# No barrier between sorting and experts, w3 transposed by the host, and four x^T copies on VectorE

## The chip, the cores and the metric

One Trainium2 chip, one of its cores; the kernel runs as one program on that core. The metric is device time in microseconds (us) of one execution; the kernel before took 1210.99 us (median of 3 runs, 1210.58 to 1211.58).

## The reference

All data are float32. Three parts follow each other.

- Attention for 4 batches of 8 heads, 576 positions, head width 64: scores `q k^T / 8`, those below the row's maximum less `tau` are masked, softmax, times `v`. The result is `x`, 2304 tokens by 512.
- A mixture of 8 experts: `logits = x @ w_gate`, plus `log1p(exp(x @ w_noise)) * noise`; each token takes its two best experts with softmaxed weights, and an expert computes `relu(x @ w1[e]) @ w2[e]` (512 to 1024 to 512).
- A gated layer on the mixture's output: `(((x @ w1) * (x @ w2)) @ w3) @ w_out`, with `w3` 1024 by 1024 and `w_out` 1024 by 512.

## The kernel before

The kernel has three stages, each written as a block with one instruction list for every engine. At the end of a block all engines meet at a barrier, and the next block begins behind it. Where full precision is needed, a float32 matrix is split into a rounded part (`hi`, type fp32r, made by ScalarE) and the rest (`lo`, made by VectorE or GpSimd as raw minus `hi`), and TensorE adds three products, hi by hi, hi by lo and lo by hi.

**Attention** (`attention`, the first 320 us) writes x to DRAM. Beside it SyncE loads `w3`, in its natural layout, and `w_out` into SBUF (L230, L232), and at its end the first four tiles of x (L249).

**Sorting** (`routing`) works on 18 tiles of 128 tokens, in a loop over n. In step n TensorE transposes x tile n (L736, four 128x128 transposes), transposes a quarter of a column block of `w3` (L727, for n below 16), and multiplies x^T of tile n-1 by the gate matrix (L744). ScalarE copies x^T out of PSUM (L802), makes the `hi` part of the transposed w3 piece out of PSUM (L806), and in every odd step the `hi` part of a row block of `w_out` (L810). VectorE copies the logits (L829) and makes w3's `lo` part (L834). GpSimd makes `w_out`'s `lo` part (L708). Two PSUM banks and two SBUF buffers hold x^T, two banks the logits.

Behind this loop TensorE runs the product w34 = w3 @ w_out, 64 steps of three matmuls (L766), so that the gated layer needs one matrix less. VectorE computes beside it the two best experts of each token (L853 to L888), waits for a rank matmul that stands behind 24 of the 64 steps (L784, L785), computes the slot of each token (L897 to L939), and builds 36 one-hot pairs (L945, L946), which TensorE multiplies (L774), two of them and one step of the product in turn. A slot belongs to a unit of 624 tokens of one expert, and one unit has 5 blocks of up to 128 rows. When the units are known, SyncE loads w1 and w2 of the first unit's expert (L679). ScalarE copies the eight finished row blocks of w34 out of PSUM (L822), and SyncE stores them (L683). When the slots are known (L954), GpSimd gathers the five row blocks of the first unit out of DRAM (L715, an indirect DMA each).

**Experts and gated layer** (`dense`) begin behind the barrier. TensorE transposes the five gathered blocks (L1169). ScalarE splits w1 (`e_w_hi`, L1265, four pieces of 128x1024) and the transposed rows (L1269) in turn, VectorE makes the `lo` parts in the same alternation, three of w1 (L1368) and five of x (L1362), and GpSimd makes the fourth of w1 (L1120). Then a loop over units runs: first products (L1189), second products (L1201), scatter of the results. Behind it come six chunks of the gated layer (L1237, L1251). In the trace `k_raw` and `k_w_raw` are buffers of several uses (x tiles, x^T, w34 on their way; raw w1 and w2), `r_w_nat` is w3 as loaded, and `e_x_rows` the gathered rows.

## Time and profile before

| | before |
|---|---|
| median of 3 runs | 1210.99 us |
| the profiled execution's own time | 1210.36 us |
| its span, first to last instruction | 1208.6 us |
| TensorE busy, of the span | 1163.4 us (96%) |
| VectorE, ScalarE, GpSimd busy | 462.9, 496.7, 467.3 us |
| mean granted TensorE clock | 0.985 |

The span is what the trace covers, and the execution's time is 1.8 us longer. A busy TensorE is a TensorE with matmuls in its pipeline. PEclk is the clock that it was granted: 1.00 is the level of 2.4 GHz, 0.50 that of 1.2 GHz. The span in 40 slices of 30 us:

```profile
PE   5999999999899799999999999999959999999998
PEclk9999999999999899999999999999979999999999
```

The digits are tenths. Slice 14 (393 to 423 us) is the one where sorting ends and the experts begin.

### The profile page before, as it was taken

The page shows a single profiled execution, that of the slowest core. Times are in us where ns is not written, and L with a number is a line of the kernel's source. Part 1 is how long each engine was busy: PE and PEld are TensorE (multiplying, and loading weights), DVE is VectorE, ACT ScalarE, POOL GpSimd, SP SyncE. Part 2 cuts the span into 40 slices and gives each one's busy share as a digit, 9 for nine tenths or more (in the row PEclk, how much of TensorE's full clock was granted, in tenths as well). Part 3 has the DMA queues.
Part 4 walks back from the last instruction along what each step waited for, and adds up shares of the span by engine and source line. Part 5 has one row for each costly group of instructions (what it writes and reads, how often), then busy time and mean ns, then how long its engine had stood idle before and what let it go on. Part 6 is the DMA issues. An engine that isn't in the chain of part 4 may idle for free.

```text
span 1208.6 us, 20525 instructions
## 1 busy us (share of the span) xinstructions
PE 1163.4 (96%) x6960; PEld 999.7 (83%) x6960; DVE 462.9 (38%) x1006; ACT 496.7 (41%) x951; POOL 467.3 (39%) x544
## 2 busy tenths in 40 slices
PE   5999999999899799999999999999959999999998
PEld 4677677676697598989898998989859999898997
DVE  6777777777356421212121211212123131231211
ACT  4677676766551242334333333333342122231211
POOL 4766667664120244546464645555441000000000
PEclk9999999999999899999999999999979999999999
DMA  5332433421423534333333242324230201112000
GB/s 176 107 129 99 140 120 130 140 84 51 131 73 122 200 121 167 101 131 113 117 116 130 100 141 87 138 95 129 95 121 1 79 12 67 41 37 78 9 18 27
DMA packets 57234, 120.11 MB, mean 99 GB/s; under 512 B 10032, under 2 KB 18224, under 8 KB 57200
## 3 DMA queue, kind: packets, MB, share of 16 engines
q1 hardware_dynamic: 50400, 97.64, 23.7%
q0 software_dynamic: 6800, 22.03, 5.6%
q8 instruction: 20, 0.33, 0.1%
q14 instruction: 14, 0.11, 0.0%
HBM read 97.89 MB, written 21.76 MB: 99 GB/s over the span
## 4 chain that ended last, share of the span: by engine, by line
PE 64%; DVE 1%; DMA 1%; ACT 0%; issue 0%; SPq 0%; POOLq 0%; DVEq 0%; ACTq 0%
PE ps L1189 18%; PE ps L1201 18%; PE ps L1237 17%; PE ps L1251 8%; PE ps L1169 2%; PE ps L1212 1%; DMA k_w_raw<-y_scratch 0%; DVE e_w_lo L1368 0%; DMA y_scratch<-e_y_sb,e_dest 0%; DVE e_xT_lo L1362 0%; DVE k_w_raw L1389 0%; DVE e_xT_lo L1395 0%; SPq L1086 0%; ACT e_w_hi L1265 0%; ACT k_w_raw L1311 0%
## 5 line engine op out<-in xcount | busy, mean ns | idle before, releaser
L1120 POOL TENSOR_TENSOR e_w_lo<-k_w_raw,e_w_hi 128x512 fp32r<-128x512 f32 (+1 forms) x97 | 160.2, 1667 | 70.3 <-ACT e_w_hi L1265 69.4
L1189 PE MATMUL ps<-e_xT_hi,e_w_hi 128*128 128x312 f32 x512 | 157.8, 308 | 0.2 <-issue 0.2
L1189 PE MATMUL ps<-e_xT_lo,e_w_hi 128*128 128x312 f32 x512 | 157.4, 307 | 0.0
L1189 PE MATMUL ps<-e_xT_hi,e_w_lo 128*128 128x312 f32 x512 | 157.3, 307 | 0.0
L1377 DVE SCALAR_TENSOR_TENSOR e_hT_lo<-ps,e_hT_hi 128x312 fp32r<-128x312 f32 x128 | 61.8, 483 | 195.9 <-ACT e_hT_hi L1286 195.9
L504 DVE TENSOR_REDUCE neg_max<-ps 128x1 f32<-128x576 f32 x144 | 109.0, 757 | 63.6 <-PE ps L330 59.3
L1237 PE MATMUL ps<-e_xT_hi,e_w_hi 128*128 128x384 f32 x384 | 129.2, 337 | 1.6 <-DVE e_xT_lo L1395 1.6
L1237 PE MATMUL ps<-e_xT_hi,e_w_lo 128*128 128x384 f32 x384 | 129.0, 336 | 0.0
L1237 PE MATMUL ps<-e_xT_lo,e_w_hi 128*128 128x384 f32 x384 | 129.0, 336 | 0.0
L1201 PE MATMUL ps<-e_w_hi,e_hT_hi 128*128 128x512 f32 (+1 forms) x320 | 128.5, 402 | 0.0
L1201 PE MATMUL ps<-e_w_hi,e_hT_lo 128*128 128x512 f32 (+1 forms) x320 | 125.2, 391 | 0.0
L1201 PE MATMUL ps<-e_w_lo,e_hT_hi 128*128 128x512 f32 (+1 forms) x320 | 124.6, 389 | 0.0
L515 DVE SCALAR_TENSOR_TENSOR prob<-ps,thr,expo 128x576 f32<-128x576 f32 x144 | 116.1, 806 | 1.2 <-ACT expo L446 0.6
L1286 ACT ACTIVATE e_hT_hi<-ps 128x312 fp32r<-128x312 f32 x128 | 55.2, 431 | 132.1 <-PE ps L1189 132.1
L463 ACT ACTIVATE pT<-ps 128x512 f32<-128x512 f32 x144 | 86.1, 598 | 50.4 <-PE ps L354 46.1
L446 ACT ACTIVATE expo<-ps,neg_max 128x576 f32<-128x576 f32 x144 | 105.7, 735 | 0.0
L1189 PEld LDWEIGHTS ps<-e_xT_hi,e_w_hi 128*128 128x128 f32 x512 | 97.4, 190 | 1.0 <-issue 0.6
L1189 PEld LDWEIGHTS ps<-e_xT_lo,e_w_hi 128*128 128x128 f32 x512 | 97.2, 190 | 0.3
L1189 PEld LDWEIGHTS ps<-e_xT_hi,e_w_lo 128*128 128x128 f32 x512 | 97.2, 190 | 0.0
L1362 DVE TENSOR_TENSOR e_xT_lo<-ps,e_xT_hi 128x512 fp32r<-128x512 f32 x45 | 31.1, 691 | 169.8 <-ACT e_xT_hi L1269 168.8
L330 PE MATMUL ps<-k_hi,q_st 128*128 128x288 f32 x256 | 85.0, 347 | 10.6 <-DVE q_st L574 10.1
L1409 DVE TENSOR_TENSOR e_y_sb<-ps,e_y_sb 128x384 f32<-128x384 f32 x48 | 26.8, 558 | 175.8 <-PE ps L1237 175.8
(206 smaller groups left out, 2326.7 us busy)
## 6 DMA issues: line engine op xcount, KB each, us to landing
k_w_raw<-in_moe_w SPq DMA_DIRECT2D x18, 2048.0 KB, 8.4
a_q_raw<-in_q SPq DMA_DIRECT2D x15, 640.0 KB, 4.5
a_k_raw<-in_k SPq DMA_DIRECT2D x15, 576.0 KB, 5.6
k_w_raw<-y_scratch SPq DMA_DIRECT2D x10, 768.0 KB, 5.5
v_sb<-in_v SPq DMA_DIRECT2D x16, 352.0 KB, 2.8
k_raw<-x_scratch SPq DMA_DIRECT2D x18, 256.0 KB, 2.7
out<-e_x_rows SPq DMA_DIRECT2D x18, 256.0 KB, 2.0
x_scratch<-e_x_rows SPq DMA_DIRECT2D x16, 256.0 KB, 2.3
```

What stands on the lines that cost most here:

```text
L330: last = nc.tensor.matmul(slot(t)[:, half, :], q_st[par][:, t % 2, cols], kT[par][:, t % 2, a:b], start=(r == 0), stop=(r == 1))
L446: nc.scalar.activation(expo[(par + t) % 2][:].rearrange("p (a c) -> p a c", a=2), slot(t), ACT.Exp, bias=neg_max[:, s:s + 1], scale=1.0).t ...
L463: nc.scalar.activation(dst, src, ACT.Copy).then_inc(main_copied, 1)
L504: nc.vector.tensor_reduce(out=neg_max[:, s:s + 1], in_=slot(t), op=ALU.max, axis=mybir.AxisListType.XY, negate=True).then_inc(max_done, 1)
L515: nc.vector.scalar_tensor_tensor(out=prob[unit_slot(par, t)][:, a:a + SEQ].rearrange("p (a c) -> p a c", a=2), in0=slot(t), scalar=thr[:, ...
L1120: nc.gpsimd.tensor_tensor(lo[:, c, :], raw[:, c, :], as_f32(hi[:, c, :]), ALU.subtract).then_inc(lo_sem, 1)
L1189: last = nc.tensor.matmul(ps[:, 2 * (f % 2) + half, 0:HALF], w[:, c, f * P:(f + 1) * P], x[:, c, cols], start=(c == 0 and r == 0), stop=(c ...
L1201: last = nc.tensor.matmul(ps[0:rows_of(b), 4 + b % 2, :], h[:, f, b * P:b * P + rows_of(b)], w[:, f, :], start=(f == 0 and r == 0), stop=( ...
L1237: last = nc.tensor.matmul(ps[:, 2 * i + f % 2, 0:GW], w, x[:, k, :], start=(k == 0 and r == 0), stop=(k == DC - 1 and r == 2))
L1251: last = nc.tensor.matmul(ps[:, 4 + t % 2, :], g[:, f, t * P:(t + 1) * P], w, start=(f == 0 and r == 0), stop=(f == FC - 1 and r == 2))
L1286: nc.scalar.activation(hT_hi[:, f, half * HALF:(half + 1) * HALF], ps[:, 2 * (f % 2) + half, 0:HALF], ACT.Relu).then_inc(hT_hi_done, 1)
L1377: nc.vector.scalar_tensor_tensor(out=hT_lo[:, f, cols], in0=ps[:, 2 * (f % 2) + half, 0:HALF], scalar=0.0, in1=as_f32(hT_hi[:, f, cols]), ...
```

## The change

Two changes stand in one kernel.

1. `routing` and `dense` no longer open a block each. Each returns its five instruction lists, and one block runs the sorting list and then the expert list of every engine, with no barrier between them. The first unit's w1 is now split inside the sorting stage: ScalarE makes its four `hi` pieces behind the sixth of the eight w34 copies, GpSimd makes the fourth `lo` piece ahead of the gathers, and VectorE makes the other three behind the slots, ahead of the first `lo` part of x. `w1_hi` and `w1_lo` get memory of their own, which no tile of the sorting stage uses, so that they can be written while the sort runs.
2. The host passes `w3` transposed. The w3 transposes on TensorE are gone, and ScalarE and VectorE make w3's `hi` and `lo` from SBUF (`w3T_raw`) and not from PSUM. Of the 18 copies of x^T out of PSUM, those of tiles 2, 6, 10 and 14 are made by VectorE; two semaphores count the copies, one for each engine.

The barrier between attention and sorting stays. The diff, without the lines whose indentation alone changes:

```diff
-        @block.tensor   (routing)
-            def transpose_w3(n):
-                jc, i0 = n // 2, 4 * (n % 2)
-                if n >= 2:
-                    pe.wait_ge(w3_lo, n - 1)
-                for a in range(4):
-                    last = nc.tensor.transpose(ps[:, 6 + n % 2, a * P:(a + 1) * P],
-                                               w3_nat[:, i0 + a, jc * P:(jc + 1) * P], ident[:])
-                last.then_inc(w3T_done, 1)
+    def on_dve(n):
+        return n % 4 == 2
+    def copied(n):
+        before = sum(on_dve(i) == on_dve(n) for i in range(n))
+        return (xT_by_dve if on_dve(n) else xT_by_act), before + 1
...
                 if n >= 2:
-                    pe.wait_ge(xT_copied, n - 1)
+                pe.wait_ge(*copied(n - 2))
...
-                pe.wait_ge(xT_copied, n + 1)
+            pe.wait_ge(*copied(n))
...
-                if n < NT3:
-                    transpose_w3(n)
...   (routing, ScalarE)
+            if not on_dve(n):
                 act.wait_ge(xT_done, n + 1)
...
-                    act.wait_ge(w3T_done, n + 1)
-                    nc.scalar.activation(w3T_hi[:, jc, i0 * P:(i0 + 4) * P], ps[:, 6 + n % 2, :], ACT.Copy)
+                nc.scalar.activation(w3T_hi[:, jc, cols], w3T_raw[:, jc, cols], ACT.Copy).then_inc(w3_hi, 1)
...   (behind the w34 copy of row block i)
+            if i == FC - 3:
+                act.wait_ge(keep.w1_loaded, 16)
+                for c in range(DC):
+                    nc.scalar.activation(keep.w1_hi[:, c, :], keep.w1_raw[:, c, :], ACT.Copy)
+                        .then_inc(keep.w1_hi_done, 1)
...   (routing, VectorE)
+            if on_dve(n):
+                dve.wait_ge(xT_done, n + 1)
+                nc.vector.tensor_copy(xT[n % 2], ps[:, n % 2, :]...).then_inc(xT_by_dve, 1)
...
-                    nc.vector.tensor_tensor(w3T_lo[:, jc, cols], ps[:, 6 + n % 2, :], as_f32(w3T_hi[:, jc, cols]),
+                nc.vector.tensor_tensor(w3T_lo[:, jc, cols], w3T_raw[:, jc, cols], as_f32(w3T_hi[:, jc, cols]),
...   (routing, GpSimd, ahead of the wait for the slots and the gathers)
+        pool.wait_ge(keep.w1_hi_done, DC)
+        nc.gpsimd.tensor_tensor(keep.w1_lo[:, DC - 1, :], keep.w1_raw[:, DC - 1, :],
+                                as_f32(keep.w1_hi[:, DC - 1, :]), ALU.subtract).then_inc(keep.w1_lo_done, 1)
...   (dense, GpSimd and ScalarE)
-            low(0, DC - 1, w1_raw, w1_hi, w1_lo, w1_hi_done, w1_lo_done, DC)
-            act.wait_ge(w1_loaded, 16)
-                if b < DC:
-                    split_hi(0, b, w1_raw, w1_hi, w1_hi_done)
...   (dense, VectorE)
-            for b in range(BLK):
-                if b < DC - 1:
-                    dve.wait_ge(w1_hi_done, b + 1)
+        for c in range(DC - 1):
+            dve.wait_ge(w1_hi_done, c + 1)
...   (build and lay_out)
+            with ExitStack() as early:
+                route = routing(nc, ps, ident, keep, Mem(nc, early), m, x_dram, w34_dram, ...)
+            with ExitStack() as late:
+                apply = dense(nc, ps, ident, keep, Mem(nc, late), m, x_dram, ..., out)
+                block = late.enter_context(nc.Block())
+                @block.tensor
+                def _(pe):
+                    route[2](pe)
+                    apply[2](pe)
...   (the same for the other four engines)
+    out["moe2_w3"] = inputs["moe2_w3"].T
```

On TensorE the step of the first loop shrinks. Before, from the step of tile 2 on (`k_raw` is the x tile, `r_w_nat` is w3, `r_wr` the gate matrix):

```order
L736 MATMUL ps<-ident,k_raw 128x128 x4
L727 MATMUL ps<-ident,r_w_nat 128x128 x4
L744 MATMUL ps<-r_wr,k_raw 128x96 x4
L736 MATMUL ps<-ident,k_raw 128x128 x4
L727 MATMUL ps<-ident,r_w_nat 128x128 x4
L744 MATMUL ps<-r_wr,k_raw 128x96 x4
```

and now, from the step of tile 2 on:

```order
L729 MATMUL ps<-ident,k_raw 128x128 x4
L737 MATMUL ps<-r_wr,k_raw 128x96 x4
L729 MATMUL ps<-ident,k_raw 128x128 x4
L737 MATMUL ps<-r_wr,k_raw 128x96 x4
L729 MATMUL ps<-ident,k_raw 128x128 x4
```

The group in the middle of each step is gone, and nothing else moved between the steps.

On GpSimd, around the gathers of the first unit (`e_w_lo` is the `lo` part of w1), before:

```order
L708 TENSOR_TENSOR r_wo_lo<-k_w_raw,r_wo_hi 128x512 x8
L712 COPY e_rows<-k_slot_token 128x5
L715 DMA e_x_rows<-x_scratch,e_rows 128x512 x5
L595 UNCONDITIONAL_BRANCH
L1104 UNCONDITIONAL_BRANCH
L1120 TENSOR_TENSOR e_w_lo<-k_w_raw,e_w_hi 128x1024
```

and now:

```order
L709 TENSOR_TENSOR r_wo_lo<-k_w_raw,r_wo_hi 128x512 x8
L713 TENSOR_TENSOR e_w_lo<-k_w_raw,e_w_hi 128x1024
L716 COPY e_rows<-k_slot_token 128x5
L719 DMA e_x_rows<-x_scratch,e_rows 128x512 x5
L1043 TENSOR_LOAD k_n_units
```

The subtraction for w1 moved from behind the barrier to a place ahead of the gathers, and so beside VectorE's one-hots.

## Rows read from the trace of the kernel before

**Rows 1.** Waits, 318 to 430 us: engine line waited for: us in total, times, longest.

```profile
DVE r_cum L897 <- PE ps L785: 6.2, 1, 6.2
```

**Rows 2.** Timeline, first loop: start us, us, engine line op, out<-in, xcount [idle before <-releaser].

```profile
326.83 0.60 PE L727 MATMUL ps<-ident,r_w_nat 128*128 128x128 f32 x4
...
327.27 1.03 PE L744 MATMUL ps<-r_wr,k_raw 128*128 128x96 f32 x8
...
328.14 0.60 PE L736 MATMUL ps<-ident,k_raw 128*128 128x128 f32 x4
328.34 0.17 DVE L829 COPY r_logit<-ps 128x16 f32<-128x16 f32 x1 [0.97 <-PE ps L744]
...
352.52 0.48 PE L766 MATMUL ps<-r_wo_hi,r_w3T_hi 128*128 128x512 f32 x1
```

**Rows 3.** Timeline, 868 to 902 us, ScalarE and VectorE on the same shapes.

```profile
869.75 0.69 DVE L1362 TENSOR_TENSOR e_xT_lo<-ps,e_xT_hi 128x512 fp32r<-128x512 f32 x1 [5.24 <-ACT e_xT_hi L1269]
881.62 2.50 DVE L1422 TENSOR_TENSOR e_w_lo<-k_w_raw,e_w_hi 128x512 fp32r<-128x512 f32 x4 [5.27 <-ACT e_w_hi L1336]
897.35 4.27 ACT L1352 ACTIVATE e_hT_hi<-k_raw 128x512 fp32r<-128x512 f32 x8
```

**Rows 4.** Timeline, end of the one-hots, and the kinds that move beside them.

```profile
392.66 0.60 ACT L822 ACTIVATE k_raw<-ps 128x512 f32<-128x512 f32 x1 [8.52 <-PE ps L766]
399.00 0.28 DVE L945 TENSOR_SCALAR r_oh_lo<-r_iota_lo,r_slot_lo 128x128 f32<-128x128 f32 x1
400.44 0.58 PE L774 MATMUL ps<-r_oh_blk,r_oh_lo 128*128 128x96 f32 x4
419.32 2.36 POOL L1120 TENSOR_TENSOR e_w_lo<-k_w_raw,e_w_hi 128x1024 fp32r<-128x1024 f32 x1 [10.19 <-ACT e_w_hi L1265]
```

**Rows 5.** Timeline, 907 to 912 us, GpSimd beside VectorE.

```profile
907.38 1.50 DVE L1400 TENSOR_TENSOR g_gT_lo<-e_y_sb,e_hT_lo 128x384 fp32r<-128x384 f32 x1
911.53 0.55 DVE L1400 TENSOR_TENSOR g_gT_lo<-e_y_sb,e_hT_lo 128x384 fp32r<-128x384 f32 x1
...
908.43 2.85 POOL L1157 TENSOR_TENSOR e_xT_hi<-k_raw,e_hT_hi 128x512 fp32r<-128x512 f32 x2
```

**Rows 6.** DMA issues at 408.2, 381.3 and 382.4 us: xcount, KB, us to landing.

```profile
e_x_rows<-x_scratch,e_rows POOLq DMA_INDIRECT x1, 4.7
...
k_w_raw<-in_moe_w SPq DMA_DIRECT2D x1, 2048.0 KB, 7.7
...
k_w_raw<-in_moe_w SPq DMA_DIRECT2D x1, 2048.0 KB, 12.7
```

**Rows 7.** Timeline, from the slots to the first expert product.

```profile
402.34 0.26 POOL L712 COPY e_rows<-k_slot_token 128x5 int32<-128x5 int32 x1 [51.48 <-DVE k_slot_token L954]
...
408.18 0.95 POOL L715 DMA_INDIRECT e_x_rows<-x_scratch,e_rows  x1 [0.30 <-issue]
413.46 1.94 PE L1169 MATMUL ps<-ident,e_x_rows 128*128 128x128 f32 x8 [6.26 <-PEq L595]
...
420.03 1.09 PE L1169 MATMUL ps<-ident,e_x_rows 128*128 128x128 f32 x4 [0.64 <-DVE e_xT_lo L1362]
...
421.35 0.60 PE L1189 MATMUL ps<-e_xT_hi,e_w_hi 128*128 128x312 f32 x1 [0.23 <-issue]
```

**Rows 8.** Windows: us, then PE, PEld, DVE, ACT, POOL busy (x), PEclk, DMA share, GB/s.

```profile
407.00:409.00 2.00, 0.20 (x1) 0.00 (x0) 0.00 (x0) 0.60 (x1) 1.70 (x2) 1.00 0.71 176
...
411.00:413.00 2.00, 0.00 (x0) 0.00 (x0) 0.00 (x0) 0.00 (x0) 0.00 (x0) 0.84 0.37 125
...
423.00:425.00 2.00, 2.00 (x9) 2.00 (x9) 0.00 (x0) 0.15 (x1) 1.70 (x2) 0.50 0.66 102
...
427.00:429.00 2.00, 2.00 (x16) 2.00 (x16) 0.48 (x1) 1.08 (x3) 1.68 (x3) 1.00 1.02 420
```

**Rows 9.** Timeline, GpSimd's scatter issue, alone and beside four subtractions of VectorE.

```profile
876.05 0.99 POOL L1136 DMA_INDIRECT y_scratch<-e_y_sb,e_dest  x1 [2.49 <-ACT e_y_sb L1298]
882.01 1.11 POOL L1136 DMA_INDIRECT y_scratch<-e_y_sb,e_dest  x1 [4.97 <-ACT e_y_sb L1298]
```

More of the change, by code:

```diff
@@ new lines, in routing @@
+    OH = 4
+    rev = m.sb("r_rev", [P, TT, NE])
+    rows_before = m.sb("r_rows_before", [P, P])
+    ones = m.sb("r_ones", [P, P])
+    iota_lo = m.sb("r_iota_lo", [P, P])
+    iota_u = m.sb("r_iota_u", [P, NU, NE])
+    dest1 = [m.sb(f"r_dest1_{i}", [P, TT]) for i in range(2)]
+    spare, val, tmp = keep.spare, keep.val, keep.tmp
+    work = [m.sb(f"r_work{i}", [P, TT, NE]) for i in range(6)]
+    small = [m.sb(f"r_small{i}", [P, TT]) for i in range(6)]
+    hot = [m.sb(f"r_hot{i}", [P, TT, NE]) for i in range(2)]
@@ new lines, in routing @@
+    both = m.sb("r_both", [P, TT, NE])
+    pad = 16
+    cum = [m.sb(f"r_cum{i}", [P, pad + TT, NE]) for i in range(2)]
+    ucum = [m.sb(f"r_ucum{i}", [P, 4 + NE]) for i in range(2)]
+    units = m.sb("r_units", [P, NE])
+    ubase = m.sb("r_ubase", [P, NE])
+    uwork = m.sb("r_uwork", [P, NU, NE])
+    urow = m.sb("r_urow", [P, NU])
+    slot_lo = [m.sb(f"r_slot_lo{i}", [P, TT]) for i in range(2)]
+    slot_blk = [m.sb(f"r_slot_blk{i}", [P, TT]) for i in range(2)]
+    itmp = m.sb("r_itmp", [P, TT], I32)
@@ L799, in _, with scalar @@
+    def scalar(act):
+        for n in range(TT):
+            if not on_dve(n):
                 act.wait_ge(xT_done, n + 1)
@@ new lines, in gpsimd, with copy_gates @@
+            pool.sem_inc(y_free, 1)
+        for b in range(BLK):
+            wait_alone(pool, gathered[b], n * 16 + 16, keep.passed)
+        def copy_gates(c, first=False):
+            if not first:
+                wait_alone(pool, mixed, GT * c, keep.passed)
+            for i in range(2):
+                nc.gpsimd.tensor_copy(gates[i][:], keep.gate[i][:, bass.ds(GT * c, GT)]).then_inc(gates_ready, 1)
+        copy_gates(0, True)
+        for k, c in enumerate(ODD):
+            pool.wait_ge(g_w2_hi_done, FC // 2 + k + 1)
+            nc.gpsimd.tensor_tensor(w2_lo[:, c, :], w2_raw[:, c, :], as_f32(w2_hi[:, c, :]), ALU.subtract)\
+                .then_inc(g_w2_lo_rest, 1)
@@ L1434 @@
+    return sync, gpsimd, tensor, scalar, vector
 class Keep:
```

1396 lines of the change are left out of this document (685 added, 711 removed).

## The prediction

> **What bounds the kernel now.** I read the timeline first, in the two stretches that the change touches, then the waits and the DMA issues there, then the clock by windows. Over the whole span TensorE is busy 96%, and behind the first expert product nothing is edited, so what is gained must come ahead of 421.35 us, and it stays gained if all later work simply starts earlier.
>
> The first loop of the sorting stage is bound by TensorE. In [rows 2] its transposes of w3 start at 326.83, the gate product at 327.27 and the next x transposes at 328.14, and none of them has idle time before it: 0.44 us for each group of four transposes and 0.87 for a gate product, 1.74 us a step. The product of w3 follows at 352.52, right behind the loop.
>
> The middle, from 352.52 to the slots, is a chain over both engines. VectorE waits 6.2 us for the rank matmul [rows 1], which stands behind 24 steps of the product, and from there VectorE's slots and then the alternation of one-hots and product steps set the pace. Its length starts at the first product and not at the logits, and so it moves as a block with the end of the first loop.
>
> The gap is between the last sorting product (TensorE is busy for 0.20 us of 407 to 409, rows 8, so it ends at 407.2) and the first expert product at 421.35. What the barrier costs in it is less than it looks. TensorE waits 6.26 us for the barrier's release at 413.46 [rows 7], but the fifth gather is issued at 408.18 and lands 4.7 us later, at 412.9 [rows 6, 7]. The release came 0.5 us behind that landing, so a kernel without barrier would have to wait for it too, with its fifth block at least. What really stands in the open is the time behind the release: 413.46 to 421.35, 7.9 us, in which five transposes alternate with the splits of w1 and x on ScalarE and VectorE.
>
> **The change part by part**, against the profiled execution's own 1210.36 us, which is 0.63 below the median of the runs.
>
> *w3 transposes removed.* 16 groups by 0.44 us = 7.0 us off an engine that has no idle time in this loop. What is late next? ScalarE now reads the w3 piece from SBUF: 4.27 us for eight of that shape [rows 3], 0.53 each, so 24 such (16 of w3, 8 of w_out) and 12 x^T copies at no more than the 0.60 of a w34 copy of that shape [rows 4] are 19.9 us, under the 16 x 1.31 = 21 us of TensorE. VectorE takes 0.63 us for a subtraction from SBUF (2.50 for four, rows 3) and 0.69 for one of 128x512 out of PSUM [rows 3], 16 x 0.63 + 4 x 0.69 + 17 x 0.17 = 15.7 us, also under it. Both stay hidden, with 1 to 5 us to spare.
>
> *Four x^T copies on VectorE.* They wait in VectorE's order behind the logits of the tile before. In [rows 2] VectorE starts on the logits at 328.34, 0.20 us after TensorE turned to the next transposes at 328.14. The x^T copy comes 0.09 later and, priced as the 0.69 of the PSUM subtraction of the same size [rows 3], ends 0.98 behind that turn, and with some 0.12 for the signal the gate product of this tile can begin at 1.10, where the transposes would have let it begin at 0.44. Stall: 0.66 us, four times, 2.7 us. Bounds: 0 (if ScalarE would have been as late) and 4 x 1.3 (if w3's subtraction is in front as well). I take 2.7, by the rows named. Net for the loop: 7.0 - 2.7 = 4.3 us earlier.
>
> *Split of w1 inside the sort.* Its load is issued at 381.3 and lands 7.7 us later [rows 6], at 389.0, and ScalarE comes to it behind the sixth w34 copy, 392.66 + 0.60 [rows 4]. Four pieces of 128x1024, twice 0.53 each, end near 397.5; the seventh w34 copy is due only behind eight more steps of the product, each in turn with two one-hots, so this costs ScalarE nothing. If the load landed after 393.3, each us more would push the split by one.
> GpSimd's subtraction, 2.36 us [rows 4], then runs from 397.5 to 399.9, beside VectorE's last one-hots (the last pair begins at 399.00). Does it disturb them? In [rows 5] a subtraction on VectorE with both inputs in SBUF took 1.50 us beside GpSimd's subtractions and 0.55 without them, and ended 0.45 behind the start of GpSimd's next one at 908.43; GpSimd's pair there took 2.85. So one waits out the other's whole instruction. If the one-hots are held like this, the last three start at 399.9 and, at some 0.45 us each (an estimate: the 0.28 of one half, rows 4, and a second half of like size, less their overlap), are there at 401.2, where the last TensorE group on them began at 400.44 [rows 4]: the alternation ends about 1.0 us later, counting the signal. Bounds 0 and 2.4, the whole instruction. I take 1.0.
> The Trainium skill (SBUF — State Buffer, "Who interferes with whom") says that VectorE and GpSimd share one pair of ports, which whoever starts first holds for its whole instruction, and that copies and tensor_scalar in a two-port mode are held as well as operations with two SBUF inputs. The trace agrees for the latter (1.50 against 0.55); no row shows it for the one-hots. By the rule the sum has the 1.0, without it 0.
>
> *The gap.* Now the slots lead to gathers without change (402.34 to 408.18 + 4.7 = 412.9, in old times), while VectorE makes its three parts of w1 (3 x 1.2, twice the 0.63 above, done before 408) and is then free for x, and ScalarE is free once the last w34 copy is made, its 0.60 in 407 to 409 [rows 8]. Blocks 0 to 3 are transposed as they land, beside the later gathers. Behind 412.9 stand only the fifth block's transposes and the step to the product, 420.03 to 421.35 = 1.32 us at the low clock [rows 7], with 0.1 of signal: 414.3 instead of 421.35, 7.0 us. The `lo` part of the fifth block is needed for the second half of the first column block only, behind twelve matmuls. The gathers now have VectorE's subtractions beside them. The nearest row is GpSimd's scatter at 882.01 beside four subtractions, 1.11 us instead of 0.99 [rows 9]; three gathers by 0.12 make 0.3 us, bounds 0 and 3.6 (three held subtractions of 1.2).
> The store of w34 and its reloading move ahead of the barrier's old place; the reload cannot start until the last store, issued behind that copy, has landed, when the last gather is already under way, so I cost it at nothing. Loads of the second unit start some 8 us earlier and are due 27 us later: nothing.
>
> *The clock.* It was whole in 407 to 409, fell while TensorE was idle (0.84 in 411 to 413), stood at half in 423 to 425 and was whole again in 427 to 429 [rows 8], and 2 us then held 16 matmuls instead of 9, those cut by the edges counted. I take the same loss after the change, since TensorE is nearly idle from 407.2 to 413 there too: five short groups.
>
> **Sum.** 4.3 - 1.0 + 7.0 - 0.3 = 10.0 us. 1210.36 - 10.0 = 1200.4 by the profiled execution; with the 0.6 of the median 1201.0.
>
> **The rivals.**
> - *The clock stays up.* For it: two of the five transposes follow directly on the last product and the others come every 1.3 to 2 us. Against: in the gap before it fell within 5 us, and the five groups fill a third of the time at best. From 421.35 to some 426 the work is at half clock, so whole clock would save about 2 us of it, and half of the last transposes' 1.09: 2.5 us, 1198.5.
> - *VectorE becomes the bound of the first loop.* For it: its subtractions now have two SBUF inputs, and GpSimd's `w_out` subtractions (half of the 2.36, 1.2 us, in every second step) run beside them, which [rows 5] shows to be exclusive. Four steps would take 4 x 0.63 + 4 x 0.17 + 0.69 + 2 x 1.2 = 6.3 us, instead of the 5.9 of TensorE with its stall; the loop then gains 16 x 1.74 - 4 x 6.3 = 2.6 instead of 4.3: 1202.7. Against: not all of GpSimd's time falls on a subtraction.
> - *The gathers starve.* If VectorE's subtractions hold GpSimd's gathers for their full length, 3.6 instead of 0.3: 1204.3. The same page of the Trainium skill tells of descriptors for GpSimd's DMAs that wait for VectorE's two-port operations, but a subtraction of two tensors is, by its inference, not among them. [Rows 9] speaks against it with 0.12.
> - *The whole gap goes*, as one expects of a removed barrier. From 407.2 to 421.35 less one transposition, 13 us, and 4.3 before: 1193.7. It would need blocks that have landed by 407.2; the fifth lands at 412.9.
> - *Slower.* GpSimd's gathers now stand behind its w1 subtraction, and that behind a load. They follow slots that are ready at 402.3 [rows 7]; so every us by which the load lands later than 402.3 - 2.4 - 4.2 = 395.7 delays all of the first unit by one. The forecast's gain, and the 1.0 that the one-hots then no longer cost, is used up 11 us later, at 406.7, or 25 us after the issue at 381.3. Its neighbour, queued behind it, took 12.7 [rows 6], and it took 7.7. With 30 us it would be 1216.
>
> **How the numbers follow.** Forecast 0.62, clock 0.14, VectorE bound 0.12, starving 0.06, whole gap 0.03, the late load 0.02, and 0.01 that nothing measurable changes. The forecast's own range is 1199 to 1203 from the bounds of the stall and the one-hots; the range for 8 in 10 takes in the clock, and the VectorE bound and starving together with the upper bound of the one-hots: 1197 to 1204.6. A measurement of this kernel can tell about 0.2% or 2.4 us from no change. All cases but the last two are below 1208.6: faster 0.97, within 0.2% 0.01, slower 0.02.
>
> **What would show it.** The first product of w3 near 348.2 (now 352.52), with gaps of about 0.7 us on TensorE before four gate products; the steps between at 1.3 us. One-hots that last 2 us beside GpSimd's subtraction, and the copy of the slots about 3.3 us earlier than now. Blocks 0 to 3 transposed before the last gather has landed, the fifth right behind its landing, and the first expert product near 411.4. Wrong would be: the first expert product waiting for a part of w1 or for VectorE, a w1 load that lands after 395, or later stages that are longer than now by more than 0.5 us.

## The result, and the profile after

The changed kernel takes 1201.74 us (median of 4 runs, 1200.45 to 1201.95), against 1210.78 us for the kernel before beside it (4 runs, 1209.73 to 1211.58). The ratio is 0.9923 with a 95% interval of 0.9910 to 0.9937: 9.0 us faster. 1201.0 was predicted, as 10.0 us off the 1210.99 of the kernel before. The profiled execution took 1201.82 us over a span of 1200.1, against 1210.36 and 1208.6 before, so the two traces have 8.5 us between them.

The page of the kernel after, busy time and slices:

```profile
PE 1157.8 (96%) x6896; PEld 992.3 (83%) x6896; DVE 469.0 (39%) x1010; ACT 494.6 (41%) x947; POOL 470.9 (39%) x544
...
PE   5999999999899899999999999999959999999998
```

TensorE is busy for 5.6 us less than before, with 64 matmuls fewer (the transposes of w3), and idle for 2.9 us less. Slice 14 (390 to 420 us) has gone from 7 to 8 tenths. No engine came near a new bound: VectorE has 469.0 us against 462.9, GpSimd 470.9 against 467.3.

What became of each stretch, in starts read from the timelines of the two kernels:

| stretch | before | after | difference | predicted |
|---|---|---|---|---|
| start of the first loop | 320.51 | 320.23 | -0.28 | 0 |
| loop start to first product of w3 | 32.01 | 29.17 | -2.84 | -4.3 |
| first product to the copy of the slots | 49.82 | 50.62 | +0.80 | +1.0 |
| slots to first expert product | 19.01 | 12.46 | -6.55 | -7.0 + 0.3 |
| first expert product to that of the second unit | 59.28 | 58.29 | -0.99 | 0 |
| from there to the first gated product | 415.71 | 416.82 | +1.11 | 0 |
| to the end of the span | 312.26 | 312.51 | +0.25 | 0 |
| sum | | | -8.50 | -10.0 |

**The first loop.** Timeline of the kernel after, TensorE at its start (columns as in [rows 2]):

```profile
320.23 1.94 PE L729 MATMUL ps<-ident,k_raw 128*128 128x128 f32 x8 [2.71 <-PEq L100]
...
323.82 1.06 PE L729 MATMUL ps<-ident,k_raw 128*128 128x128 f32 x4
...
326.19 0.60 PE L729 MATMUL ps<-ident,k_raw 128*128 128x128 f32 x4
327.22 1.13 PE L737 MATMUL ps<-r_wr,k_raw 128*128 128x96 f32 x8 [0.42 <-DVE k_raw L827]
328.18 0.60 PE L729 MATMUL ps<-ident,k_raw 128*128 128x128 f32 x4
328.62 0.47 PE L737 MATMUL ps<-r_wr,k_raw 128*128 128x96 f32 x3
```

From 326.19 on this is what was priced. The transposes of a tile whose copy is VectorE's are followed by a gap that ends with VectorE's copy (0.42 us beside the modelled end of the matmuls; the next product begins 1.03 us behind the start of the transposes instead of 0.44, and the step lasts 1.99 us, 326.19 to 328.18). The other steps last 1.30 us, so a stall costs 0.69. The waits of 318 to 420 us (engine, line, for whom, total, times, longest) list these stalls, and with them the wait for the ranks, which is the 6.2 us that it was in [rows 1]:

```profile
DVE r_cum L895 <- PE ps L776: 6.2, 1, 6.2
...
PE ps L737 <- DVE k_raw L827: 1.7, 4, 0.4
```

The rows before 326 are what was not priced. The transposes at 323.82 take 1.06 us and not 0.60: TensorE was still at its low level, and in [rows 2], at the same place, it was not. Windows of the two kernels, before first, then after (us, PE, PEld, DVE, ACT, POOL busy, PEclk, DMA share, GB/s):

```profile
323.00:324.00 1.00, 1.00 (x9) 1.00 (x7) 0.69 (x1) 0.69 (x3) 0.00 (x0) 0.70 0.73 250
324.00:325.00 1.00, 1.00 (x12) 1.00 (x11) 0.14 (x2) 1.00 (x2) 0.00 (x0) 1.00 0.43 145
```

```profile
325.00:326.00 1.00, 1.00 (x7) 1.00 (x7) 0.90 (x1) 0.00 (x0) 0.35 (x1) 0.50 0.20 39
326.00:327.00 1.00, 0.79 (x7) 0.55 (x6) 0.61 (x2) 0.17 (x1) 0.00 (x0) 0.99 0.75 234
```

The level rose at about 323.6 us in the kernel before and at 326.0 in the changed one.

**The one-hots.** Timeline of the kernel after, VectorE, GpSimd and ScalarE at the end of the sort:

```profile
389.92 3.89 ACT L818 ACTIVATE e_w_hi<-k_w_raw 128x1024 fp32r<-128x1024 f32 x4
...
393.89 2.39 POOL L713 TENSOR_TENSOR e_w_lo<-k_w_raw,e_w_hi 128x1024 fp32r<-128x1024 f32 x1 [45.89 <-ACT e_w_hi L818]
...
394.17 2.20 DVE L943 TENSOR_SCALAR r_oh_lo<-r_iota_lo,r_slot_lo 128x128 f32<-128x128 f32 x1 [0.18 <-PE ps L765]
...
400.02 0.26 POOL L716 COPY e_rows<-k_slot_token 128x5 int32<-128x5 int32 x1 [3.74 <-DVE k_slot_token L952]
```

ScalarE's four copies for w1 are at 389.92, GpSimd's subtraction begins at 393.89, and the one-hot that comes 0.28 us behind it takes 2.20 us instead of 0.28 and ends 0.09 behind GpSimd. The slots are copied at 400.02.

**The gap.** Timeline of the kernel after, from the first gather to the first expert product:

```profile
400.59 1.21 POOL L719 DMA_INDIRECT e_x_rows<-x_scratch,e_rows  x1 [0.30 <-POOL e_rows L716]
...
401.09 3.50 DVE L1352 TENSOR_TENSOR e_w_lo<-k_w_raw,e_w_hi 128x1024 fp32r<-128x1024 f32 x3
...
403.45 1.96 POOL L719 DMA_INDIRECT e_x_rows<-x_scratch,e_rows  x1 [0.30 <-issue]
...
406.96 0.95 POOL L719 DMA_INDIRECT e_x_rows<-x_scratch,e_rows  x1 [0.30 <-issue]
...
410.53 1.97 PE L1159 MATMUL ps<-ident,e_x_rows 128*128 128x128 f32 x8 [1.02 <-DMA e_x_rows<-x_scratch,e_rows]
...
412.48 0.60 PE L1179 MATMUL ps<-e_xT_hi,e_w_hi 128*128 128x312 f32 x1
```

The five gathers are GpSimd's line 719. The second takes 1.04 us and the third 1.96, where in the kernel before each behind the first takes 0.95 (the fifth is in [rows 7]). Both begin while VectorE's three subtractions run (401.09 to 404.59), and the third ends 0.82 us behind them. The fifth begins 6.37 us behind the first instead of 5.27. It lands 4.2 us later, at 411.16, TensorE is by then in the transposes of the fourth block (the row at 410.53 holds those of both), and the first expert product follows 1.32 us behind the landing. So the product now waits for the last gather, as forecast.

### The profile page after: what moved, and what is told of

The parts are those of the page before. It is cut to its first block, busy times and chain, and to the rows that moved or that the text cites. A ratio compares the mean times of both kernels' runs of the same rounds, so it can differ in the third digit from the quotient of the medians.

```text
span 1200.1 us, 20382 instructions
## 1 busy us (share of the span) xinstructions
PE 1157.8 (96%) x6896; PEld 992.3 (83%) x6896; DVE 469.0 (39%) x1010; ACT 494.6 (41%) x947; POOL 470.9 (39%) x544
## 4 chain that ended last, share of the span: by engine, by line
PE 69%; DVE 2%; DMA 1%; issue 0%; POOL 0%; ACT 0%; SPq 0%; POOLq 0%; DVEq 0%
PE ps L1179 18%; PE ps L1191 18%; PE ps L1227 17%; PE ps L1241 8%; PE ps L757 2%; PE ps L1159 2%; PE ps L737 2%; PE ps L765 1%; PE ps L1202 1%; PE ps L729 1%; DMA e_x_rows<-x_scratch,e_rows 0%; DMA k_w_raw<-y_scratch 0%; POOL e_x_rows L719 0%; DMA y_scratch<-e_y_sb,e_dest 0%; DVE k_raw L827 0%
```

## The experiments

Twelve kernels ran, in four groups. The kernels of a group share runs of the kernel before, whose medians were 1210.62, 1210.50, 1210.52 and 1210.59 us. The interval of a ratio reaches some 0.0015 to either side, which is 1.8 us. Smaller differences between changed kernels are therefore read from the traces, at the place of the edit, and the medians are given beside them.

### One part alone, and the other

The barrier's part alone: the first loop transposes w3 on TensorE and copies with ScalarE, as before; the diff against the changed kernel puts these lines back:

```
-        return n % 4 == 2
+        return False
+            if n < NT3:
+                transpose_w3(n)
-    out["moe2_w3"] = inputs["moe2_w3"].T
```

> One part of the change alone: no barrier, w1 split early, store and reload of w34 ahead; the first loop is as in the kernel before (w3 transposed on TensorE, all x^T copies on ScalarE). Theory: the two parts meet nowhere and add up, so this one gains what the trace shows between the first product and the first gated product: gap 6.55, less 0.80 for the one-hots that wait for GpSimd, plus or minus 0.3 for the later units and the clock: 5.5 to 6.0 us below before, near 1205.0 us. Rival: the gap's gain depends on the first loop (the w1 load of 7.7 us lands in time only because of the order of DMAs there), and it comes out more than 1 us away from this.

Measured 1205.33 us (1204.19 to 1205.82), ratio 0.9952 (0.9938 to 0.9965): 5.3 us. In its trace slots to first expert product takes 12.53 us (403.58 to 416.11) and the one-hot 2.17, as in the changed kernel. So what the gap gives does not depend on the first loop.

The w3 part alone, in the kernel before; barrier, w1 and w34 are untouched:

```
-                if n < NT3:
-                    transpose_w3(n)
+                if on_dve(n):                      # n % 4 == 2; ScalarE skips these
+                    dve.wait_ge(xT_done, n + 1)
+                    nc.vector.tensor_copy(xT[n % 2], ps[:, n % 2, :]...).then_inc(xT_by_dve, 1)
+    out["moe2_w3"] = inputs["moe2_w3"].T
```

> The other part alone: w3 comes transposed from the host, VectorE makes four of the x^T copies, and the barrier with all that lies around it is as before. Theory read from the changed kernel's trace: the loop gives 2.8 us and not the 4.3 of my prediction, since the clock is at half level over its first three tiles and the kernel before had already got through that time; 1207.8 us. Rival, by my prediction's own sum: the loop gives 4.3 us, 1206.4. Second rival: the 3.3 us by which the loop ends earlier disappear in the middle (ranks and slots wait for something else when it starts earlier): less than 2 us, above 1208.8.

Measured 1206.95 us (1205.88 to 1207.78), ratio 0.9967 (0.9955 to 0.9979): 3.7 us, between theory and rival. The two parts give 5.3 + 3.7 = 9.0 us, what both together gave, though each is known to some 1.5 us only. The loop took 29.35 us in its trace (320.56 to 349.91), 29.17 in the changed kernel, and here too the clock was low until 326.7. That trace could not decide between "the loop gives 2.8" and "the loop gives 4.3 and the clock took 1.4"; the next one did.

### The changed kernel once more: when does the clock rise?

> The changed kernel unchanged, for two readings. First the moment at which the clock rises in the first loop. Theory: it is not set by the kernel's loop; six profiled executions so far had the low level for 3.2 (before), 4.8, 5.8, 5.9, 5.8 and 5.2 us behind the loop's first transpose, and each us of it costs half a us until the first product of the w34 stage: 32.01 us with 3.2 and 32.79 with 4.8 for the loop with w3's transposes. So this one again has between 3 and 6 us, and its distance to the first product is 26.3 us plus half of that, within 0.2. Rival: without w3's transposes the clock always stays low for 5 us and more, and 1.4 us of the expected gain is lost by the change itself. Second, the time: 1201.7, as before, within 0.5.

Measured 1201.76 us (1199.83 to 1203.05), ratio 0.9928 (0.9914 to 0.9941). Its profiled execution was the one of 1199.83, and its window at the start of the loop is:

```profile
323.00:324.00 1.00, 1.00 (x9) 1.00 (x9) 0.29 (x3) 1.00 (x3) 0.01 (x1) 0.76 0.96 328
```

Same kernel, but the level rose at 323.5, 3.3 us behind the loop's start instead of 5.8, and the first product came after 28.00 us instead of 29.17. With it stand these, each from one execution:

| kernel | clock rises after, us | loop start to first product, us |
|---|---|---|
| w3 transposed by TensorE: before | 3.1 | 32.01 |
| the same, 960 bytes shifted (below) | 3.1 | 32.01 |
| the same, without barrier | 4.7 | 32.79 |
| w3 by the host: changed kernel, again | 3.3 | 28.00 |
| the same, w1 piece behind the gathers (below) | 5.1 | 28.85 |
| the same, first execution | 5.8 | 29.17 |
| the same, w3 part alone | 6.2 | 29.35 |

(The rise is worked out from the window in which PEclk lies between 0.50 and 1.00.) Each us at the low level costs half a us, in both loops. At a like moment the loop with w3 by the host is 32.01 - 28.00 = 4.0 us shorter, 4.1 with the 0.2 us that its clock was later; 4.3 was forecast. So some 1.3 of the 1.46 us that seemed to be missing between the two profiles is the clock's, in one execution of each, and the rest is the price. One kernel shows an early and a late rise, so w3 from the host does not force the late one. Whether it makes it more frequent is not shown: of the eleven traces of kernels with w3 by the host two rise after 3.3 and 4.1 us and nine after 5.0 to 6.5, of the three with the transposes two after 3.1 and one after 4.7. What sets the moment was not looked for.

### No copies on VectorE

```
-        return n % 4 == 2
+        return False
```

> The changed kernel, but ScalarE makes all 18 copies of x^T; nothing else differs. Theory (my prediction's step): each of the four copies on VectorE stops TensorE for about 0.6 us, because VectorE comes to it only behind the logits of the tile before. Without them a cycle of four tiles lasts 4 x 1.31 = 5.2 us instead of 5.9, and the kernel is some 2.4 us faster than the changed one: 1199.3 us. Rival: ScalarE, with 16 x^T copies of about 0.5 and 24 weight copies of 0.52 (20.5 us for the loop against TensorE's 21), becomes the bound, its copies come as late as VectorE's did, and the time stays at 1201.7. Second rival: since the clock is low at the start of the loop, only the copies behind the clock's rise matter, three of the four: 1199.9.

Measured 1199.58 us (1199.07 to 1200.50), ratio 0.9908 (0.9893 to 0.9923): 2.2 us faster than the changed kernel. Timeline of this kernel, TensorE in the steady part of the loop, and its first product of w3:

```profile
331.28 0.60 PE L729 MATMUL ps<-ident,k_raw 128*128 128x128 f32 x4
331.72 1.03 PE L737 MATMUL ps<-r_wr,k_raw 128*128 128x96 f32 x8
332.58 0.60 PE L729 MATMUL ps<-ident,k_raw 128*128 128x128 f32 x4
...
346.51 0.48 PE L757 MATMUL ps<-r_wo_hi,r_w3T_hi 128*128 128x512 f32 x1
```

Every tile takes 1.30 us and nothing waits. The clock rose after 5.9 us, as in the changed kernel with its 5.8, and the loop took 26.47 us (320.04 to 346.51) instead of 29.17: 2.7 us, four stalls of 0.69, where 0.6 each was expected. ScalarE does all copies and is still not late, so the rival falls. The four copies on VectorE cost 2.7 of the 6.8 us (4.1 + 2.7) that the w3 part could give in the loop.

### GpSimd's piece of w1 behind the gathers

```
-        pool.wait_ge(keep.w1_hi_done, DC)
-        nc.gpsimd.tensor_tensor(keep.w1_lo[:, DC - 1, :], ...)
         pool.wait_ge(slots_known, 1)
         ...                                        # the five gathers
+        pool.wait_ge(keep.w1_hi_done, DC)
+        nc.gpsimd.tensor_tensor(keep.w1_lo[:, DC - 1, :], ...)
```

> The changed kernel, but GpSimd's subtraction for the fourth piece of w1 stands behind the five gathers in its order, and no longer runs beside the last one-hots. Theory: the 0.8 us between first product and slots is the one-hot that waits for the whole of GpSimd's instruction (2.20 us instead of 0.28). With it moved, the one-hots are short again, the slots come 0.8 us sooner, and so does all behind them; GpSimd's piece is needed only for the second half of the first expert's first column block, long after it is made: 1200.9 us. Rival: the one-hots have slack, and something else (the clock, or the product steps between them) sets the slots: 1201.7. Second rival: GpSimd's subtraction now collides with VectorE's subtractions for x, which set the first expert product: slower, by up to 1 us.

Measured 1201.18 us (1200.00 to 1202.43), ratio 0.9918 (0.9905 to 0.9932). The median alone says little; the trace does. First product to slots takes 49.72 us (349.34 to 399.06) instead of 50.62, and no one-hot is longer than 0.33 us:

```profile
395.27 0.29 DVE L944 TENSOR_SCALAR r_oh_lo<-r_iota_lo,r_slot_lo 128x128 f32<-128x128 f32 x1 [0.17 <-PE ps L766]
...
402.47 1.96 POOL L716 DMA_INDIRECT e_x_rows<-x_scratch,e_rows  x1 [0.30 <-issue]
...
406.94 2.36 POOL L720 TENSOR_TENSOR e_w_lo<-k_w_raw,e_w_hi 128x1024 fp32r<-128x1024 f32 x1
```

So the 0.90 us go with the place of GpSimd's subtraction, beside VectorE's one-hots or behind the gathers. The third gather (402.47) is as long as before, 1.96. GpSimd's subtraction at 406.94 disturbs nothing: slots to first expert product takes 12.24 us.

### The gathers without VectorE's subtractions beside them

ScalarE fills `w1_lo[0..2]` with plain copies of w1 during the sort, and VectorE's loop is gone. Three of the four `lo` pieces of the first unit are then wrong values, so this kernel is for the reading of times alone:

```
+                for c in range(DC - 1):
+                    nc.scalar.activation(keep.w1_lo[:, c, :], keep.w1_raw[:, c, :], ACT.Copy)...
-        for c in range(DC - 1):
-            dve.wait_ge(w1_hi_done, c + 1)
-            nc.vector.tensor_tensor(w1_lo[:, c, :], w1_raw[:, c, :], as_f32(w1_hi[:, c, :]), ...)
```

> The changed kernel without VectorE's three subtractions for w1 beside the gathers: ScalarE fills those three pieces of w1_lo earlier, during the sort, with plain copies of w1 (so the low parts of three quarters of the first unit's w1 are wrong values, the work on all engines but these is the same). Theory: the third gather, 1.96 us instead of 0.95, is held by VectorE's subtraction with both inputs in SBUF (and the second by 0.09). Without it all gathers take 0.95, the fifth is issued 1.1 us sooner after the slots, and the first expert product comes 0.8 to 1.1 us sooner: slots to first expert product 11.5 us instead of 12.46, time 1200.8. Rival: the third gather is long because two others are under way in its queue; it stays at 1.96 and the time at 1201.7. Second rival: the gathers are short, but the landings then take 4.7 us as in the kernel before instead of 4.2, and only half of it arrives: 1201.3.

Measured 1201.13 us (1199.94 to 1202.07), ratio 0.9918 (0.9905 to 0.9932). Its gathers, by the timeline:

```profile
403.31 0.95 POOL L719 DMA_INDIRECT e_x_rows<-x_scratch,e_rows  x1 [0.30 <-issue]
...
405.81 0.95 POOL L719 DMA_INDIRECT e_x_rows<-x_scratch,e_rows  x1 [0.30 <-issue]
...
410.41 1.12 PE L1161 MATMUL ps<-ident,e_x_rows 128*128 128x128 f32 x4 [0.22 <-DMA e_x_rows<-x_scratch,e_rows]
...
411.69 0.60 PE L1181 MATMUL ps<-e_xT_hi,e_w_hi 128*128 128x312 f32 x1 [0.16 <-DVE e_xT_lo L1349]
```

All take 0.95 us (the first 1.21, as before), so it was VectorE's subtractions with two inputs in SBUF that held GpSimd's third gather. They did not hold each one: the second, which also ran beside them, took 1.04. The fifth begins 5.83 us behind the slots instead of 6.94, but lands 4.6 us after its issue instead of 4.2, and the product comes 11.71 behind the slots instead of 12.46: 0.75 of the 1.1 arrives. That is the second rival's mechanism, at a smaller price.

### The barrier put back

The changed kernel with two blocks of code instead of one, and so with the barrier between sort and experts; all the rest stays moved.

```
-                block = late.enter_context(nc.Block())
+                for stage in (route, apply):
+                    with nc.Block() as block:
-                    route[0](sp)
-                    apply[0](sp)
+                            stage[0](sp)           # and so for the other engines
```

> The changed kernel with the barrier put back between sorting and experts, everything else (w1 split early, GpSimd's piece ahead of the gathers, w3 transposed by the host, four copies on VectorE) as in the changed one. Theory: the barrier is released about 0.5 us behind the fifth landing, as before. Behind it stand five groups of transposes and ScalarE's and VectorE's work on x, with VectorE's three subtractions for w1 ahead of it: 7.9 us before, about 6 to 7 now, since ScalarE has only x to do. So of the 6.55 us that the gap gave, most is lost: 1206.5 to 1208 us. Rival: what cost the time in the gap was the split of w1 and not the barrier; then this kernel is within 1.5 us of the changed one. Beside that one reading for the small loss in the later units: their period is 57.23 us in all three kernels without barrier, and 57.10 in both with it. If the place of w1's buffers does that, it is 57.23 here too; if the barrier or the one block of code does, it is 57.10.

Measured 1208.70 us (11 runs, 1206.78 to 1209.79), ratio 0.9983 (0.9974 to 0.9992). Timeline of this kernel behind the release:

```profile
404.60 0.94 POOL L719 DMA_INDIRECT e_x_rows<-x_scratch,e_rows  x1 [0.31 <-issue]
...
409.50 1.94 PE L1159 MATMUL ps<-ident,e_x_rows 128*128 128x128 f32 x8 [5.90 <-PEq L1480]
409.51 3.50 DVE L1352 TENSOR_TENSOR e_w_lo<-k_w_raw,e_w_hi 128x1024 fp32r<-128x1024 f32 x3 [9.71 <-PEq L1480]
...
413.75 1.94 PE L1159 MATMUL ps<-ident,e_x_rows 128*128 128x128 f32 x8 [2.30 <-DVE e_xT_lo L1347]
...
417.63 0.60 PE L1179 MATMUL ps<-e_xT_hi,e_w_hi 128*128 128x312 f32 x1 [0.20 <-issue]
```

The fifth gather begins at 404.60, 5.83 us behind the slots and not 6.94 as in the changed kernel, since it has no subtractions beside it, and yet the transposes start at 409.50, with the release, and then wait for VectorE (2.30 us), which first makes its three pieces of w1. Slots to first expert product takes 18.86 us; 19.01 in the kernel before. The early split by itself is worth 0.15 us here, and not the 1 to 2 us that I expected, because VectorE's pieces now stand ahead of x in its order instead of between. The 6.4 us between this kernel and the changed one are the barrier's.

### The mends together

Three edits at once: copies on ScalarE and GpSimd's piece behind the gathers, as in the two diffs above, and VectorE's pieces of w1 each behind one x subtraction:

```
-        for c in range(DC - 1):
-            dve.wait_ge(w1_hi_done, c + 1)
-            nc.vector.tensor_tensor(w1_lo[:, c, :], ...)
-        for b in range(BLK):
+        xT_low(0, 0)
+        for b in range(1, BLK):
             xT_low(0, b)
+            if b < DC:
+                nc.vector.tensor_tensor(w1_lo[:, b - 1, :], ...)
```

> The changed kernel with three edits that the traces point to: all x^T copies on ScalarE, GpSimd's piece of w1 behind the gathers, and VectorE's three pieces of w1 each behind one of the first x subtractions instead of ahead of all. Theory: the gains add up, 2.4 (no stall of four gate products), 0.9 (no held one-hot) and 0.8 to 1.1 (no held gather), less up to 0.5 where VectorE and GpSimd now hold each other behind the gathers: 1197.2 to 1198 us. Rival: the third edit gives nothing, since the landings and not the issues set the fifth block: 1198.6. Second rival: the first expert product now waits for a piece of w1, because VectorE and GpSimd hold each other there: above 1199.

Measured 1198.71 us (1197.41 to 1199.50), ratio 0.9905 (0.9889 to 0.9920). Loop and one-hots gave their parts (first product to slots 49.71 us); the gap gave nothing, 12.30 us, though every gather behind the first took 0.95:

```profile
402.49 2.36 POOL L720 TENSOR_TENSOR e_w_lo<-k_w_raw,e_w_hi 128x1024 fp32r<-128x1024 f32 x1
...
403.13 2.81 DVE L1357 TENSOR_TENSOR e_w_lo<-k_w_raw,e_w_hi 128x1024 fp32r<-128x1024 f32 x1
...
405.86 0.68 DVE L1348 TENSOR_TENSOR e_xT_lo<-ps,e_xT_hi 128x512 fp32r<-128x512 f32 x1
...
406.69 0.81 PE L1160 MATMUL ps<-ident,e_x_rows 128*128 128x128 f32 x4 [1.12 <-DVE e_xT_lo L1348]
```

VectorE's first piece began 0.64 us behind GpSimd's and took 2.81 us instead of 1.2, the third x subtraction came at 405.86, and TensorE waited 1.12 us for it. The fifth gather had landed at 406.07, so the last 0.62 us before the transposes at 406.69 are VectorE's. The time is the first rival's, the cause the second's: GpSimd's subtraction, moved away from the one-hots, now stood beside the next instruction with two inputs in SBUF. To test this, VectorE made the fourth piece too:

```
-            pool.wait_ge(keep.w1_hi_done, DC)          # GpSimd's piece, gone
+            nc.vector.tensor_tensor(w1_lo[:, c, :], ...)   # c = 0..2 behind xT_low(0, c + 1),
+                                                           # then c = 3, ahead of xT_low(0, 4)
```

> Like the kernel with three mends, but VectorE makes the fourth piece of w1 too, ahead of its fifth x subtraction, and GpSimd none. Theory: in the kernel with three mends the gathers were short (0.95 each) and yet nothing arrived, because GpSimd's subtraction behind them held VectorE's first piece of w1 (2.81 us instead of 1.2) and with it the third x subtraction, for which TensorE waited 1.12 us. Without GpSimd's piece VectorE's pieces take 1.2 each, the transposes follow the landings, and slots to first expert product takes 11.3 to 11.7 us instead of 12.30: 1197.9 us. Rival: VectorE's four pieces between the x subtractions are too much for it by themselves (4 x 1.2 + 5 x 0.69 = 8.3 us behind a first block that lands some 4.5 us after the slots), TensorE waits for the fourth of them: 12.3 us or more, 1198.7 or above.

Measured 1198.22 us (1197.84 to 1198.81), ratio 0.9898 (0.9883 to 0.9913). VectorE's pieces take 1.2 us each and TensorE waits for landings alone:

```profile
401.66 0.94 POOL L716 DMA_INDIRECT e_x_rows<-x_scratch,e_rows  x1 [0.30 <-issue]
...
403.30 1.22 DVE L1351 TENSOR_TENSOR e_w_lo<-k_w_raw,e_w_hi 128x1024 fp32r<-128x1024 f32 x1
...
406.63 0.79 PE L1156 MATMUL ps<-ident,e_x_rows 128*128 128x128 f32 x4 [1.02 <-DMA e_x_rows<-x_scratch,e_rows]
...
407.93 0.60 PE L1175 MATMUL ps<-e_xT_hi,e_w_hi 128*128 128x312 f32 x1 [0.52 <-issue]
```

Slots to first expert product is 12.11 us, 0.19 shorter and not 0.6 or more. The fifth gather begins 5.84 us behind the slots and lands 4.9 us later, against 4.5 in the kernel with three mends: the landing came 0.4 us later and took back most of the 0.62. Of the 1.1 us that short gathers save, the landing takes back 0.4 in the kernel without the subtractions and 0.7 here. This goes with the spacing of the gathers in every trace: the fifth lands 4.4 to 4.9 us behind its issue in the eight traces in which all gathers behind the first take 0.95 us, and 3.8 to 4.3 in the six with the long third one. What makes the difference inside each group, no run tells.

### The later units, and 64 bytes

The table above has 1.11 us that nobody had forecast, in stages that the change does not touch. The starts of the units' first products show it. Here are two of them for the kernel before, then two for the changed one (timelines, TensorE):

```profile
594.81 0.30 PE L1189 MATMUL ps<-e_xT_hi,e_w_hi 128*128 128x312 f32 x1
...
651.91 0.30 PE L1189 MATMUL ps<-e_xT_hi,e_w_hi 128*128 128x312 f32 x1
```

```profile
585.19 0.31 PE L1179 MATMUL ps<-e_xT_hi,e_w_hi 128*128 128x312 f32 x1
...
642.42 0.31 PE L1179 MATMUL ps<-e_xT_hi,e_w_hi 128*128 128x312 f32 x1
```

57.10 us before and 57.23 after, in every unit from the third on. Most of it lies in the last 24 matmuls of a unit, which follow each other by 0.233 us on average instead of 0.229, all at whole clock. All kernels with the changed layout had 57.23, the one with the barrier put back too, so the barrier is not the cause. The layout differs by three small buffers of 320 bytes that now stand ahead of the experts' ones, 960 bytes in all. I added 960 unused bytes to the kernel before, and 64 to the changed one:

```
+            outer.enter_context(nc.sbuf_tensor("pad", [P, 240], F32))   # before
+            outer.enter_context(nc.sbuf_tensor("pad", [P, 16], F32))    # after
```

> The kernel before, with 960 bytes per partition allocated and never used ahead of the experts' buffers, which is how far these buffers stand further on in the changed kernel. The only question is the period of the later units. Theory: it is the place of the buffers that costs TensorE 0.13 us in each unit, most of it in the last 24 matmuls, so the period is 57.23 us instead of 57.10. Rival: w1's loads and splits from the sorting stage on, or the order of the code, do it: 57.10 remains.

> The changed kernel with 64 unused bytes per partition ahead of the experts' buffers, so that these are 1024 bytes from their old place instead of 960. Theory: the loss in the later units depends on the place modulo some power of two, and 1024 gives back the period of 57.10 us; the kernel is 0.8 to 0.9 us faster than the changed one, 1200.9. Rival: it is not the remainder but the absolute place or something else: 57.23 and 1201.7.

Two starts of a unit in each, the shifted kernel before first:

```profile
594.65 0.31 PE L1189 MATMUL ps<-e_xT_hi,e_w_hi 128*128 128x312 f32 x1
...
651.88 0.31 PE L1189 MATMUL ps<-e_xT_hi,e_w_hi 128*128 128x312 f32 x1
```

```profile
585.58 0.30 PE L1179 MATMUL ps<-e_xT_hi,e_w_hi 128*128 128x312 f32 x1
...
642.67 0.30 PE L1179 MATMUL ps<-e_xT_hi,e_w_hi 128*128 128x312 f32 x1
```

57.23 and 57.09: both theories hold to the hundredth, and since the shifted kernel before has the old order of instructions, the order is not the cause either. Whether it is the remainder by 1024 or by another number, two shifts do not tell. The shifted kernel before took 1212.15 us in its one run (1210.52 for before), the shifted changed one 1201.18 (1201.02 to 1202.38), ratio 0.9923 (0.9909 to 0.9937), 0.6 less than the changed kernel's second timing and not clearly different from it. The period is shown, a gain in the time is not by this run.

The last kernel joins the 64 bytes to the one in which VectorE makes all four pieces:

> The kernel in which VectorE makes all four pieces of w1, with the 64 unused bytes ahead of the experts' buffers. Theory: place and order are independent, so this one has a period of 57.10 us in the later units and is 0.6 to 0.9 us faster than the same without the 64 bytes (1198.22): 1197.4 us. Rival: the place of x, w1 and the gathers' buffers also changes the first unit, and the gain differs from this by over 0.5.

Measured 1195.97 us (1195.88 to 1196.89), ratio 0.9882 (0.9866 to 0.9899): 14.6 us faster than before, 5.8 faster than the changed kernel and the fastest of all. The period is 57.09. Against the kernel without the 64 bytes it is 2.25 us faster, where 0.6 to 0.9 was expected and the units explain 0.9 at most: by the time this is the rival's case, by its reason it is not. The traces have the first expert product at 407.99 and 407.93 us, so the first unit is not the cause. The last gated transposes are at 1134.81 and 1136.91; 0.5 us of these 2.1 is there at the start of the eighth unit, and most of the rest arises between it and the second group of gated transposes, a stretch in which the low level of the clock both began and ended some 3 us earlier in this execution (it rose near 885 against 888). Whether that is chance or goes with the length of the kernel stays open.

## Why the prediction came out

By the median of the runs it was 0.7 us too low, well inside its range; the gain was 9.0 us and not 10.0. By the traces the gain was 8.5, and that it came out so near is in part luck, since two misses of 1.0 and 1.1 us behind the first expert product cancel. Of its steps:

- **First loop, -4.3.** The profiles show -2.84; at a like moment of the clock it is 4.0 to 4.1, and the stall of four tiles that it contains was 2.7, as forecast (the kernel without these copies). The transposes gave 6.8 where 7.0 was forecast. The mechanism and the price were right to 0.3. What failed is the step that took the clock's loss as unchanged: I looked for the clock in the gap only and not at the start of the loop, where [rows 2] begin at whole clock because that execution's clock had risen early.
- **One-hots, +1.0.** 0.80 in the changed kernel and 0.90 by the kernel that moves GpSimd's piece. One instruction of 2.20 us where 0.28 was the rule, with bounds of 0 and 2.4. The Trainium skill (SBUF — State Buffer, "Who interferes with whom") has tensor_scalar in a two-port mode among the operations that are held; the trace agrees, 2.20 us against 0.28, though no view shows in which mode the one-hot ran.
- **Gap, -7.0.** It came to -6.55 together with the gathers, where -6.7 was forecast. The term rested on the fifth landing (411.16) and 1.32 + 0.1 us behind it; the product was 1.32 behind.
- **Gathers, +0.3.** Mis-sized: the issues cost 1.1 us. The scatter of [rows 9], 0.12 longer beside subtractions, was no measure for a gather. That the gap still came out is luck of a second error against it: the last landing took 4.2 us and not 4.7, as in all six traces with the long third gather it took less than in the others. The starving rival had the right mechanism (a gather held by a subtraction), and 1.1 of its 3.6 us. The same section of the Trainium skill infers that a tensor_tensor does not hold descriptor generation; here the third gather took 1.96 us beside VectorE's tensor_tensor and 0.95 without it, and the measurement decides. A gather also reads its row numbers (`e_rows`) from SBUF, and whether that read was held or the writing of the descriptors, no run here tells.
- **Clock in the gap, 0.** It was low until 414.8 us, 2.3 us of the first unit instead of 4.7, and that unit is 0.99 us shorter. Over the executions 1.2 to 4.9 us of a first unit ran at the low level, so a term of this size cannot be told for a single execution.
- **Later stages, 0.** +0.13 us in each unit by the place of the buffers, which no row of before could show; about 0.9 us in all. The prediction had named later stages that are longer by over 0.5 us as a sign of being wrong: from the second unit to the first gated product they are, by 1.11, and the shorter first unit hides it in the time.
- **The signs.** First product of w3 near 348.2, slots 3.3 us earlier, first expert product near 411.4 were forecast; 349.40, 2.3 and 412.48 came, each about 1 us late, by the clock in the loop. The order of events was the forecast one.

The two that were not forecast, -1.0 for the first unit and +1.1 behind it, cancel, and so do -0.3 ahead of the loop and +0.25 at the end. What is left between 10.0 and 8.5 is the loop's 1.5 us, some 1.3 of it the clock's. None of the rivals took place as a whole. VectorE was not the bound of the loop: its subtractions rose to 0.79 us on average beside GpSimd's (0.87 and 1.74 where they met), without a wait of TensorE for them.

## What to carry to other kernels

The removed barrier gave here only the time between the last data's landing and the first use; read when the last transfer lands before pricing the wait. When VectorE and GpSimd get work beside each other, look at what stands next to the new instruction on the other engine: GpSimd's piece held a one-hot, and moved behind the gathers it held VectorE's piece of w1 and with it an x subtraction, and VectorE's pieces held a gather. Before a stage is called unchanged, compare its period to the hundredth, and compare two profiles only after setting off where the clock rose.

## What I had not expected of the hardware

- 960 bytes per partition of shift in SBUF made a unit 0.13 us longer (57.23 against 57.10), at an equal order of instructions, and 64 bytes more took it back (57.09). The matmuls of 128x512 were 2% slower in the last block of each unit.
- A gather by GpSimd (0.95 us) was drawn out to 1.96 us by VectorE's tensor_tensor with both inputs in SBUF.
- The moment at which TensorE's granted clock rose behind the same start varied by 2.5 us between two executions of one kernel (323.5 and 326.0), at half a us of time for each.
- Five gathers issued 1.25 us apart landed later than those with a longer pause between two of them: 4.4 to 4.9 us behind the issue of the fifth, in eight traces, against 3.8 to 4.3 in six.
